# First layers of experts 1 to 3 as seven half-size products per pair of hidden blocks

## The edit

Expert 0 stays as it was, except that its scaled outputs are copied to y_acc in place of being added to a zeroed one. For experts 1 to 3 the first layer of two hidden blocks and one chunk is read as a product of matrices of 2 x 2 blocks (weights: 2 hidden blocks by 2 halves of the inner 512; x: 2 halves of the inner 512 by 2 halves of the 512 tokens) and made of seven products of blocks in place of eight, by Winograd's form of Strassen's method. Each product is 6 matmuls of 256 columns. Four sums of weight blocks are made and split by GpSimd, ahead of each expert; four sums of x blocks by VectorE during expert 0, and all seven x operands of a chunk are kept in DRAM (x_rows) and loaded in front of each chunk, in two places by turns. The seven products land in two alternating banks and in banks 2 and 3; ScalarE copies three of the sums out of PSUM, and VectorE makes the remaining additions, before ReLU and remainder. `down` of the pair before stands between the products. The buffers of g are two and not four, the weight pieces are loaded as two halves, the probabilities chunk by chunk, and the last two `down` of the mixture stand behind the first hidden half of the last layer.

In the diff, x_block, form_block and w_block are slices of x_all, of the loaded forms and of the split weights.

```diff
+HC = TC // 2
+YR = 4
+GR = 2
+FORM = 4 * HC
+FORMS = 7
+XC = 2 * DB * TC
+XSPLIT = FORMS * FORM
...
         p_rows = nc.dram_tensor("p_rows", [2 * 32, P], F32).ap()
 
-        x_hi = sb("x_hi", [P, DB * N_TOK], F32R)
-        x_lo = sb("x_lo", [P, DB * N_TOK], F32R)
+        x_rows = nc.dram_tensor("x_rows", [NC, P, FORMS * FORM], F32).ap()
...
-            p_all = sb("p_all", [P, E_N * N_TOK], F32, moe)
-            g_hi = sb("g_hi", [P, 4, TC], F32R, moe)
-            g_lo = sb("g_lo", [P, 4, TC], F32R, moe)
-            y_part = sb("y_part", [P, DB, TC], F32, moe)
+            p_now = sb("p_now", [P, TC], F32, moe)
+            g_hi = sb("g_hi", [P, GR, TC], F32R, moe)
+            g_lo = sb("g_lo", [P, GR, TC], F32R, moe)
+            s_hi = sb("s_hi", [P, FB // 2, 3, HC], F32R, moe)
+            s_lo = sb("s_lo", [P, FB // 2, 3, HC], F32R, moe)
+            c_even = sb("c_even", [P, TC], F32, moe)
+            c_odd, u1, u2, form_a, form_b, form_c = (sb(name, [P, HC], F32, moe) for name in
+                                                     ("c_odd", "u1", "u2", "form_a", "form_b", "form_c"))
+            y_part = sb("y_part", [P, YR, TC], F32, moe)
             y_acc = sb("y_acc", [P, DB * N_TOK], F32, moe)
-            x2_hi = [sb(f"x2_hi{r}", [P, DB, P], F32R, moe) for r in range(2)]
-            x2_lo = [sb(f"x2_lo{r}", [P, DB, P], F32R, moe) for r in range(2)]
+            form_tail = sb("form_tail", [P, 2 * FORM], F32R, moe)
+            x2_hi, x2_lo = ([x_all[:, XSPLIT + (2 * part + r) * DM:XSPLIT + (2 * part + r + 1) * DM].rearrange("p (d t) -> p d t", d=DB)
+                             for r in range(2)] for part in range(2))
...
+        def p_row(n):
+            rows = p_rows[0:E_N * TT, :].rearrange("c t -> (c t)")
+            return rows[n * TC:(n + 1) * TC].partition_broadcast(P)
...
-            rows = p_rows[0:E_N * TT, :].rearrange("c t -> (c t)")
-            sp.dma_start(p_all[:], rows.partition_broadcast(P)).then_inc(p_loaded, 16)
-            with sp.Fori(FB // 2, (E_N + 1) * FB // 2) as j:
+            def load_half(piece, half, done):
+                columns = slice(half * DM, half * DM + DM)
+                sp.dma_start(w_raw[piece % 2][:, columns], weights_in[piece, :, columns]).then_inc(done[piece % 2], 16)
+            def load_ups(piece):
                 for r in range(2):
-                    piece_load(2 * j + r, r)
+                    sp.wait_ge(up_split, piece + r - 1)
+                    load_half(piece + r, 0, up_in)
+            def load_downs(piece):
+                for r in range(2):
+                    sp.wait_ge(down_split, piece + r - 1)
+                    load_half(piece + r, 1, down_in)
+            sp.dma_start(p_now[:], p_row(0)).then_inc(p_loaded, 16)
+            load_ups(FB)
+            load_downs(FB)
+            for c in range(NC):
+                for form, (k, half) in enumerate(((0, 0), (1, 0), (1, 1))):
+                    for part in range(2):
+                        blocks = x_all[:, c * XC + part * DB * TC:c * XC + (part + 1) * DB * TC].rearrange("p (d t) -> p d t", d=DB)
+                        source = blocks[:, 2 * k:2 * k + 2, half * HC:(half + 1) * HC]
+                        first = form * FORM + part * TC
+                        target = x_rows[c, :, first:first + TC].rearrange("p (d t) -> p d t", d=2)
+                        sp.dma_start(target, f32(source)).then_inc(forms_out[c], 16)
+            for batch in range(2 * NC):
+                c, dd = batch // 2, batch % 2
+                sp.wait_ge(x_step, X_FORM * (batch + 1))
+                source = (s_hi, s_lo)[batch % 2][:].rearrange("p a b c -> p (a b c)")[:, 0:8 * HC].rearrange("p (a t) -> p a t", t=HC)
+                target = x_rows[c, :, 3 * FORM:].rearrange("p (a d t) -> p a d t", d=2, t=HC)[:, :, dd, :]
+                sp.dma_start(target, f32(source)).then_inc(stage_out[batch % 2], 16)
+            for piece in range(FB + 2, (E_N + 1) * FB, 2):
+                e, p = (piece - 2) // FB, (piece - 2) % FB // 2
+                if e < E_N:
+                    sp.wait_ge(w_step, w_forms_of(e, p) + W_FORM)
+                load_ups(piece)
+                load_downs(piece)
...
+                    where = y_acc[:, c * TC + d * N_TOK:c * TC + d * N_TOK + TC]
+                    if e == 0:
+                        gp.tensor_scalar(where, y_part_of(n, d), 1.0, 1.0, ALU.mult, ALU.mult).then_inc(y_added, 1)
+                    else:
+                        gp.tensor_tensor(where, where, y_part_of(n, d), ALU.add).then_inc(y_added, 1)
...
             def up_piece(e, f):
 
-                gp.wait_ge(w_in_sem[f % 2], 16 * (FB // 2) * (e + 1) + 16 * (f // 2 + 1))
-                gp.wait_ge(h_full, FB * (NC * e + NC - 1) + f + 1)
-                split_half(e, f, 0, up_rounded, up_split)
+                gp.wait_ge(up_in[f % 2], 16 * (FB // 2) * e + 16 * (f // 2 + 1))
+                if e == 0:
+                    gp.wait_ge(h_full, FB * (NC - 1) + f + 1)
+                else:
+                    gp.wait_ge(form_full, EVENTS * (pair_of(e, NC - 1, f // 2) + 1))
+                if e + 1 < E_N and f % 2 == 1:
+                    split_part(e, f, HC, HC, up_rounded, up_split)
+                else:
+                    split_part(e, f, 0, DM, up_rounded, up_split)
...
+            def w_forms(e, p):
+                base = w_forms_of(e, p)
+                a11, a12, a21, a22 = (w_raw[r][:, k * HC:(k + 1) * HC] for r in range(2) for k in range(2))
+                s1 = [w_block(w, 2 * p + 1, 0) for w in (w_hi, w_lo)]
+                s2, s3, s4 = ([s[:, p, form, :] for s in (s_hi, s_lo)] for form in range(3))
+                a, b, d = form_a[:], form_b[:], form_c[:]
+                def split(form, sums, step):
+                    gp.wait_ge(w_step, base + step)
+                    gp.tensor_scalar(form[0], sums, 1.0, 1.0, ALU.mult, ALU.mult).then_inc(w_step, 1)
+                    gp.wait_ge(w_step, base + step + 1)
+                    gp.tensor_tensor(form[1], sums, f32(form[0]), ALU.subtract).then_inc(w_step, 1)
+                if e == 1:
+                    for r in range(2):
+                        gp.wait_ge(stage_out[r], 16 * NC)
+                if base:
+                    gp.wait_ge(w_step, base)
+                gp.tensor_tensor(a, a21, a22, ALU.add).then_inc(w_step, 1)
+                split(s1, a, 1)
+                gp.tensor_tensor(b, a, a11, ALU.subtract).then_inc(w_step, 1)
+                split(s2, b, 4)
+                gp.tensor_tensor(d, a11, a21, ALU.subtract).then_inc(w_step, 1)
+                split(s3, d, 7)
+                gp.tensor_tensor(a, a12, b, ALU.subtract).then_inc(w_step, 1)
+                split(s4, a, 10)
+            def next_pieces(e, scaled):
+                for p in range(FB // 2):
+                    for f in (2 * p, 2 * p + 1):
+                        up_piece(e, f)
+                    if not scaled:
+                        w_forms(e + 1, p)
+                    if scaled and p == FB // 2 - 1:
+                        add_y(e, 1)
+                    for f in (2 * p, 2 * p + 1):
+                        down_piece(e, f, scaled)
+                    if not scaled and p in (1, FB // 2 - 1):
+                        add_y(e, 1 if p == 1 else 2)
...
+            def load_p(n):
+                if n >= 1:
+                    act.wait_ge(y_scaled, 4 + DB * n)
+                    act.dma_start(p_now[:], p_row(n)).then_inc(p_loaded, 16)
+            def load_forms(use):
+                if use >= (E_N - 1) * NC:
+                    return
+                if use < 2:
+                    act.wait_ge(h_full, FB * (use + 2))
+                else:
+                    act.wait_ge(form_full, EVENTS * (FB // 2) * (use - 1))
+                act.wait_ge(forms_out[use % NC], 16 * 6)
+                for r in range(2):
+                    act.wait_ge(stage_out[r], 16 * (use % NC + 1))
+                split, base = (FORMS - 2) * FORM, use % 2 * XSPLIT
+                rest = form_tail[:] if use % 2 else x_all[:, split:XSPLIT]
+                act.dma_start(f32(x_all[:, base:base + split]), x_rows[use % NC, :, 0:split]).then_inc(slot_in[use % 2], 16)
+                act.dma_start(f32(rest), x_rows[use % NC, :, split:]).then_inc(slot_in[use % 2], 16)
...
+            def pair_hi(n, q, p):
+                even, odd = 2 * p, 2 * p + 1
+                act.wait_ge(form_full, EVENTS * q + 1)
+                act.wait_ge(c11_done, q + 1)
+                act.activation(u1[:], bank[:, p % 2, 0:HC], ACT.Copy).then_inc(u1_done, 1)
+                act.wait_ge(form_full, EVENTS * q + 3)
+                act.wait_ge(c12_done, 1 + q)
+                act.activation(u2[:], bank[:, p % 2, 0:HC], ACT.Copy).then_inc(u2_done, 1)
+                act.wait_ge(g_lo_done, FB * n + even + 4)
+                act.activation(c_odd[:], bank[:, 3, 0:HC], ACT.Copy).then_inc(w5_done, 1)
+                if p == (2 if n % NC == 0 else 0):
```

(224 more changed lines are left out.)

98 lines of the change are left out of this document (58 added, 40 removed).

## The computation

```python
def _attn_ref(q, k, v, proj):                      # 2 x 8 heads, 768 tokens, 64 wide
    ...
    mask = q_bucket[:, :, :, None] == k_bucket[:, :, None, :]
    scores = scale * np.matmul(q, k.transpose(0, 1, 3, 2))
    scores = np.where(mask, scores, -1000000000.0)
    ...
    return np.matmul(attn, v).astype(np.float32)

def _moe_ref(x, domain_probs, w1, w2):             # x 1536 x 512; w1 4 x 512 x 1024; w2 4 x 1024 x 512
    p = domain_probs / (domain_probs.sum(-1, keepdims=True) + 1e-09)
    for e in range(E):
        h = np.maximum(x @ w1[e], 0.0)
        out += p[:, e:e + 1] * (h @ w2[e])

def _moe2_ref(x, w_in, w_out, g_ln):               # 512 -> 1024 -> 512
    h = x @ w_in
    ...
    solu = h * sm                                  # sm: softmax of h over its 1024 columns
    ln = (solu - mu) / np.sqrt(var + 1e-06) * g_ln
    return (ln @ w_out).astype(np.float32)
```

## Baseline

| | before |
|---|---|
| median of 3 executions | 901.02 us (900.92 to 901.7) |
| profiled execution's own time, and its span | 901.05 us, 898.9 us |
| TensorE matmuls, busy | 890.7 us, 99% of the span |
| TensorE weight loads | 766.5 us, 85% |
| VectorE, ScalarE, GpSimd | 377.5, 287.1, 371.1 us |
| granted TensorE clock | 1.00 in every stage |

### Its profile

The page is one execution under the profiler, slowest core; times in us unless marked ns, Lnnn a source line. Parts: engine busy times, 40 slices in busy tenths (PEclk is TensorE's granted clock), DMA queues, the critical chain, the costliest instruction groups (busy, mean ns, idle before and its releaser), DMA issues.

```text
span 898.9 us, 12972 instructions
## 1 busy us (share of the span) xinstructions
PE 890.7 (99%) x4440; PEld 766.5 (85%) x4440; DVE 377.5 (42%) x735; ACT 287.1 (32%) x590; POOL 371.1 (41%) x366
## 2 busy tenths in 40 slices
PE   8999999999999999999999999999999999999998
PEld 6999999999888888888888888888888888888886
DVE  7888889889312121212021221212121212855563
ACT  6888889889311111101010101010111111322222
POOL 7378754564462057502066401167220388411110
PEclk9999999999999999999999999999999999999999
DMA  6776667752340002200012100022100022000001
GB/s 195 182 210 194 163 177 201 194 146 65 92 188 0 0 23 93 70 0 0 0 47 93 47 0 0 0 69 73 45 0 0 0 70 71 12 23 18 18 24 47
DMA packets 25163, 64.05 MB, mean 71 GB/s; under 512 B 5441, under 2 KB 7617, under 8 KB 25001
## 3 DMA queue, kind: packets, MB, share of 16 engines
q1 hardware_dynamic: 23064, 58.53, 22.6%
q10 hardware_dynamic: 2064, 5.11, 2.3%
HBM read 36.80 MB, written 3.31 MB: 45 GB/s over the span
## 4 chain that ended last, share of the span: by engine, by line
PE 97%; DVE 1%; DMA 0%; ACT 0%; issue 0%; SPq 0%; DVEq 0%
PE bank L1094 10%; PE bank L1095 10%; PE bank L1108 10%; PE bank L1096 10%; PE bank L1107 10%; PE bank L1109 10%; PE bank L1047 8%; PE bank L1024 7%; PE bank L1035 7%; PE bank L1129 2%; PE bank L1127 2%; PE bank L1161 2%; PE bank L1128 2%; PE bank L1160 2%; PE bank L1159 2%; PE bank L1008 2%
## 5 line engine op out<-in xcount | busy, mean ns | idle before, releaser
L901 DVE SCALAR_TENSOR_TENSOR g_lo<-bank,g_hi 128x512 fp32r<-128x512 f32 x96 | 66.4, 692 | 344.3 <-ACT g_hi L733 344.3
L733 ACT ACTIVATE g_hi<-bank 128x512 fp32r<-128x512 f32 x96 | 57.5, 598 | 456.9 <-PE bank L1096 456.9
L562 POOL TENSOR_TENSOR y_acc<-y_acc,y_part 128x512 f32<-128x512 f32 x48 | 60.9, 1305 | 268.7 <-DVE y_part L907 268.7
L839 DVE TENSOR_TENSOR pt_lo<-bank,pt_hi 128x384 fp32r<-128x384 f32 x192 | 97.3, 549 | 2.4 <-ACT pt_hi L666 2.4
L832 DVE TENSOR_SCALAR_CACHE_REDUCE masked<-bank 128x768 f32<-128x768 f32 x96 | 91.7, 956 | 14.2 <-PE bank L1024 7.5
L657 ACT ACTIVATE prob<-masked,row_min 128x768 f32<-128x768 f32 x96 | 90.1, 939 | 9.0 <-issue 5.3
L666 ACT ACTIVATE pt_hi<-bank 128x384 fp32r<-128x384 f32 x192 | 84.1, 491 | 26.8 <-PE bank L1035 26.8
L1035 PE MATMUL bank<-ident,prob 128*128 128x128 f32 x576 | 79.0, 272 | 0.4 <-DVE pt_lo L839 0.2
L1094 PE MATMUL bank<-x_hi,wa_hi 128*128 x192 | 74.8, 390 | 0.0
L1096 PE MATMUL bank<-x_hi,wa_lo 128*128 x192 | 74.7, 389 | 0.0
L1107 PE MATMUL bank<-g_hi,wa_hi 128*128 128x512 f32 x192 | 74.7, 389 | 0.0
(11 more groups left out here) (148 smaller groups left out, 1688.7 us busy)
## 6 DMA issues: line engine op xcount, KB each, us to landing
w_raw<-weights_in SPq DMA_DIRECT2D x40, 512.0 KB, 3.4
q_hihi<-q_hi SPq DMA_DIRECT2D x30, 192.0 KB, 4.0
k_raw<-k_t SPq DMA_DIRECT2D x8, 384.0 KB, 4.8
v_raw<-v_in SPq DMA_DIRECT2D x8, 384.0 KB, 5.0
rec_wide<-rec_rows SPq DMA_DIRECT2D x16, 192.0 KB, 3.4
p_all<-p_rows SPq DMA_DIRECT2D x1, 3072.0 KB, 10.7
out<-o_buf SPq DMA_DIRECT2D x12, 256.0 KB, 2.0
k_himask<-k_hi SPq DMA_DIRECT2D x15, 192.0 KB, 4.2
```

The costliest lines, as they stand in the source:

```text
L839: dve.tensor_tensor(pt_lo[:, m % PT, :], turned(m), f32(pt_hi[:, m % PT, :]), ALU.subtract).then_inc(pt_lo_done, 1)
```

## Timing with the edit

New time over old: 0.9874, so faster.

The changed kernel takes 890.05 us (median of 4 executions, 888.7 to 890.46) against 900.97 us before (4 executions, 900.91 to 901.7): a ratio of 0.9874, 95% interval 0.9857 to 0.9891, or 10.9 us. The profiled execution took 888.7 us, the fastest of the four, with a span of 886.9 us.

The account below looks back on a forecast made before the run. The prediction took TensorE to bound the mixture stage, with the added work beside it. From 901 us it took 16 us off TensorE and added 2 us for waits and handovers: 887 us, range 883 to 899.

Parts of the forecast that it names:

- The price of a half-size matmul: Mixture's first layer on TensorE: a 256-column matmul costs 0.119 us, not half of 0.2267; 42 take 5.00 us a pair.
- the 15.9 us taken off TensorE: Mixture's first layer: 5.00 us a pair in place of 5.44, 0.44 less, over 36 pairs.
- The 2 us allowed for handovers: Added to the kernel's time for first-use waits and handovers: 2 us.
- What was to stay hidden: Mixture: GpSimd's splits and sums, PSUM combinations and the forms' load (about 13 us a chunk) lie beside TensorE.
- GpSimd was under-priced: Mixture on GpSimd: twelve half-size form operations some 6.5 us; under 70 of an expert's about 126 us in all.
- The way to slower that was named: Mixture: forms' load 10 us late at all three experts, or combinations stall TensorE 0.9 us a pair; about 917 us.

## Afterwards

### Why the prediction was right

**The main cause.** The forecast was 887 us, with a range of 883 to 899; 890.05 us were measured. The kernel is bound by TensorE throughout the mixture, and the change takes 0.36 us off TensorE in each of 36 pairs of hidden blocks and chunks: 10.88 us before, 10.52 after. That is 13.0 us, of which some 1 us is given back elsewhere; the spans differ by 12.0 us, and the time fell from 900.97 to 890.05 us (ratio 0.9874, 0.9857 to 0.9891). That it is the matmuls, and not the rest of the change, is shown by the reverse: with everything that the change added left in, but 24 matmuls of 512 columns in place of 42 of 256, the kernel took 901.89 us, 1.0001 (0.9992 to 1.0011) of the kernel before, and the mixture 522.28 us, where it had taken 522.38.

**The price of a half-size matmul.** The prediction did not take 256 columns as half of 512, but read 0.119 us from ten early matmuls of that width. In the new products the step is 0.120 us, against 0.2267 for 512 columns. The difference, 0.1067 us for 256 columns, is 2.4 columns a ns; the rest, some 0.013 us, is taken to be paid by every matmul, at 256 columns as at 512. Of the 5.44 us of a pair's first layer the columns are 24 x 0.2133 = 5.12; an eighth of them, 0.64 us, is won. 42 matmuls in place of 24 pay 18 x 0.0133 = 0.24 us of it back, which leaves 0.40 (5.44 minus 5.04). That this is a cost by matmul and not a wait was shown by the same columns in half as many matmuls: 21 of 512 took 4.76 us a pair with the products in the same places, and the kernel 878.0 us. Whether it is a cost of the matmul or of the weight load in front of it, no run shows.

How far the two figures reach, rows of attention in the trace after show:

```profile
120.44 0.51 PE L1313 MATMUL bank<-k_himask,q_lomask 128*128 128x384 f32 x2
...
121.14 0.82 PE L1324 MATMUL bank<-ident,prob 128*128 128x128 f32 x6
```

Four matmuls of 384 columns take 0.70 us (120.44 to 121.14), 0.175 each, for 0.160 + 0.013 = 0.173 by the figures. Six transposes of 128 columns, matmuls of unrounded float32 with an identity, do not follow them: with 0.27 us for a last one, (0.82 - 0.27) / 5 = 0.11 us each, for 0.067. An ordinary matmul of 128 columns was not measured.

The Trainium skill, in "TensorE: Matmul & The Clock Gate", section "Back-to-back issue gap", gives N / 2.4 + 2.5 ns for the isolated gap of a warm matmul of N columns, which is 109 and 216 ns for 256 and 512; by it a pair would save an estimated 24 x 216 - 42 x 109 ns = 0.6 us, 21 us in all. For a stream of weight loads and matmuls, which is the case here, the same section gives about 131 ns at 512 columns. This case's traces agree with neither: 120 and 227 ns, with a weight load for every matmul and float32 operands in their rounded form. The measurement decides.

**The step that was mis-sized: the 15.9 us taken off TensorE.** It measured 13.0. At 0.120 and not 0.119 us the 42 matmuls cost 5.04 us and not 5.00, which is 1.5 us over 36 pairs. And the second layer, which the sum left as it was, became a little slower: 2.74 us a block in place of 2.72, 1.4 us over 72 blocks. With products of 512 columns in the same places, and the same work on all other engines, it took 2.72 again.

**The 2 us allowed for handovers.** They were 0.32 us in the first pair, where TensorE waited for the last remainder of expert 0, and 0.89 us in front of the hidden product of the last layer's third token tile, 1.2 us together. That second wait was GpSimd's order: with the third tile's remainder put between the last two weight pieces the gap went from the trace. The span of 898.9 us before, less 13.0, plus 1.2, less the 0.14 us by which the mixture started earlier, makes 887.0; it was 886.9. So two errors went opposite ways and in part cancelled: 2.9 us too much taken off, 0.8 us too much allowed.

**What was to stay hidden did, but for that gap.** The prediction said that weight sums, splits, combinations and the forms' load lie beside TensorE. GpSimd was under-priced: sums and splits of a pair's weights took 8.45 us (455.57 to 464.02) and not 6.5, mainly since an addition of 256 columns takes 0.74 us where one of 512 takes 1.29; in the second of the three experts it was busy for 75.8 of the 126.2 us, where the forecast had under 70. In the mixture it does not show, as the work begins in an expert's last chunk and the fourth pair, which needs the last weight sums, comes only three pairs, 31.6 us, into the next expert. The room was not large: in the first of the three experts the last of its weight sums was split at 382.42 (381.68 and 0.74), and the fourth pair began at 388.48. With the kernel after, the rows of GpSimd and of TensorE, and the stretch of the second expert (length, then busy time of TensorE, weight loads, VectorE, ScalarE and GpSimd):

```profile
381.68 0.74 POOL L717 TENSOR_TENSOR s_lo<-form_a,s_hi 128x256 fp32r<-128x256 f32 x1
...
455.57 0.74 POOL L724 TENSOR_TENSOR form_a<-w_raw 128x256 f32<-128x256 f32 x1
456.40 0.41 POOL L715 TENSOR_SCALAR wa_hi<-form_a 128x256 fp32r<-128x256 f32 x1
456.89 0.74 POOL L717 TENSOR_TENSOR wa_lo<-form_a,wa_hi 128x256 fp32r<-128x256 f32 x1
...
462.93 1.09 POOL L717 TENSOR_TENSOR s_lo<-form_a,s_hi 128x256 fp32r<-128x256 f32 x1
```

```profile
388.48 0.28 PE L1415 MATMUL bank<-x_all,wb_hi 128*128 128x256 f32 x1
```

```profile
483.16:609.40 126.24, 126.24 (x795) 114.46 (x794) 43.43 (x84) 25.82 (x73) 75.77 (x93) 1.00 0.34 128
```

The way to slower that was named, forms that arrive 10 us late or combinations that stall TensorE by 0.9 us a pair, did not come: of a chunk's forms 2,560 KB landed in 8.5 us and the rest in 11.3 (medians), and no matmul of a later pair waited. That TensorE had no idle room in a pair was shown from the other side, too: an eighth half-size product added 0.72 us to every pair, and the kernel took 914.96 us, 1.0146 of the kernel before.

**What stays open.** Executions of one kernel differ by about 2 us (901.13 to 903.14 for the kernel before), and the median of the change lies 1.35 us above its profiled execution. The gap before the last layer is not the reason: without it the spread is still 1.8 us. Why a second-layer block is 0.02 us slower behind short matmuls is not known either; the rows show that it is its first six matmuls (1.38 us, and 1.36 for the last six).

### What to carry to other kernels

Where TensorE is the bound, price a trade of few wide matmuls for more narrow ones by measured steps at both widths: the part that each matmul pays beside its columns can eat a good part of what fewer columns bring, here 0.24 of 0.64 us. Then set what a side engine has to do against the time at which TensorE first needs it, and not against one pair: what was late here was not the amount of its work but its order. A test that keeps all added work and puts the old matmul count back tells whether the rest was free; its trace tells whether a gain and a cost cancel.

### What the runs showed of the hardware

- A matmul's step was 0.120 us at 256 columns and 0.2267 at 512, both with a new weight load each, at the full granted clock; 0.175 at 384 columns. In six products of 256 columns the rows of the weight loads filled 4.31 of 4.32 us, in a block of 512 columns 2.25 of 2.74.
- Twelve 512-column matmuls behind 256-column ones took 2.74 us, behind 512-column ones 2.72, with the same work on the other engines; the first six were the slower ones.
- Half the columns cost GpSimd more than half the time: 0.74 against 1.29 us for an addition or subtraction, 0.41 against 0.63 for a rounding.
